# Attention ahead of two expert layers: the loading queue in another order, and one key mask copy on ScalarE's queue

### What is the reference?

```python
def _attn_ref(q, k, v, proj):          # q, k, v: (2, 8, 768, 64); proj: (64, 6)
    q_bits = (np.einsum('bhsd,dk->bhsk', q, proj) > 0).astype(np.int64)
    k_bits = (np.einsum('bhsd,dk->bhsk', k, proj) > 0).astype(np.int64)
    q_bucket = np.sum(q_bits * powers, axis=-1)
    k_bucket = np.sum(k_bits * powers, axis=-1)
    mask = q_bucket[:, :, :, None] == k_bucket[:, :, None, :]
    scores = scale * np.matmul(q, k.transpose(0, 1, 3, 2))
    scores = np.where(mask, scores, -1000000000.0)
    ...                                # softmax over the keys
    return np.matmul(attn, v)
def reference(...):
    attn_out = _attn_ref(q, k, v, proj)
    x = attn_out.transpose(0, 2, 1, 3).reshape(B * S, H * D)     # (1536, 512)
    x = _moe_ref(x, w_in, w_out)       # (g = h * sigmoid(1.702 h)) @ w_out, 512 -> 2048 -> 512
    return _moe2_ref(x, ...)           # top-2 of 8 experts, 512 -> 1024 -> 512, relu
```

### What was edited?

In each turn p of the SyncE loop, the sums of pair p-2 are stored and reloaded ahead of the first head's parts instead of behind them; the load of k for pair p+1 comes right behind that of q, ahead of the first head's query mask, instead of behind all of the second head's copies; the second head's query parts go before its key parts, with a semaphore for each. The first head's key mask rows are copied by ScalarE's own queue, right behind the instruction that scales the key bits. What waited for all copies of a head or pair now waits for the parts or masks that it needs.

```diff
             def load_k(p):
-                at_least(sp, asm_a, 128 * p)
-                at_least(sp, asm_b, 128 * p)
+                at_least(sp, k_low, p)
                 at_least(sp, pair_scaled, p - 2)
                 sp.dma_start(KF[:, :], kt[p]).then_inc(k_loaded, 16)
...
             def masks_a(p):
                 sp.wait_ge(bits_ready, 2 * (p + 1))
-                place(QB[0], SHARE, BITS, mask_rows(0, 0), asm_a)
-                sp.wait_ge(keys_ready, 2 * (p + 1))
-                place(KB[0], SHARE, BITS, mask_rows(0, 1), asm_a)
+                place(QB[0], SHARE, BITS, mask_rows(0, 0), masks_a_in)
 
-            def all_b(p):
+            def parts_b(p):
                 at_least(sp, s_ready, 2 * QT * p)
-                ... (six parts and two masks of the second head, all on asm_b)
+                ... (three query parts on asm_bq, then three key parts on asm_bk)
+            def masks_b(p):
+                sp.wait_ge(keys_ready, 2 * (p + 1))
+                place(QB[1], SHARE, BITS, mask_rows(1, 0), masks_b_in)
+                place(KB[1], SHARE, BITS, mask_rows(1, 1), masks_b_in)
 
-            def spread_sums(p):
+            def store_sums(p):
                 sp.wait_ge(sums_turned, p + 1)
                 sp.dma_start(sums[p], TURNED[0:2 * QT, :]).then_inc(sums_stored, 16)
+            def load_sums(p):
                 sp.wait_ge(sums_stored, 16 * (p + 1))
+                at_least(sp, k_low, min(p + 3, PAIRS))
                 for n, rows in enumerate((A, C)):
                     sp.dma_start(RSP[rows, :]..., sums[p:p + 1, ...].to_broadcast([D, QT, P])).then_inc(sums_loaded, 16)
...
             for p in range(PAIRS):
+                if p >= 2:
+                    store_sums(p - 2)
+                    load_sums(p - 2)
                 parts_a(p)
-                if p >= 2:
-                    spread_sums(p - 2)
                 if p:
                     load_v(p)
                 if p + 1 < PAIRS:
                     load_q(p + 1)
+                    load_k(p + 1)
                 masks_a(p)
-                all_b(p)
-                if p + 1 < PAIRS:
-                    load_k(p + 1)
+                parts_b(p)
+                masks_b(p)
                 if p % 2 == 0 and p // 2 + 1 < CPE:
                     load_chunk(0, p // 2 + 1, w_in[:, 0:F], w_out, 0, 0)
...
             def split_qk(p):                      # GpSimd
-                pool.wait_ge(asm_a, 128 * p)
-                pool.wait_ge(asm_b, 128 * p)
+                pool.wait_ge(asm_a, 96 * p)
+                pool.wait_ge(asm_bq, 48 * p)
                 ... (QHI, QLO)
                 pool.wait_ge(k_loaded, 16 * (p + 1))
+                pool.wait_ge(asm_bk, 48 * p)
                 ... (KHI, KLO)
...
+            def key_masks(p):                     # ScalarE
+                at_least(act, s_ready, 2 * QT * p - QT)
+                act.wait_ge(keys_ready, 2 * (p + 1))
+                rows = slice(K_ROWS, K_ROWS + BITS_OF)
+                act.dma_start(KB[0][D:SHARED, :].bitcast(F32), BITS[rows, :]).then_inc(keys_a_in, 16)
...
                     key_bits(2 * (p + 1) + 0)
                     key_bits(2 * (p + 1) + 1)
+                    key_masks(p + 1)
...
                 if j == 0:                        # TensorE, a head's first unit
-                    pe.wait_ge(asm_b if n else asm_a, 128 * (h // 2 + 1))
+                    ... (n: asm_bq, asm_bk, masks_b_in; else: asm_a, masks_a_in, keys_a_in, each of pair h // 2)
```

More of the change, by code:

```diff
@@ L279, in build @@
         asm_a = sem("asm_a")
-        asm_b = sem("asm_b")
+        asm_bq = sem("asm_bq")
+        asm_bk = sem("asm_bk")
+        masks_a_in = sem("masks_a_in")
+        masks_b_in = sem("masks_b_in")
+        keys_a_in = sem("keys_a_in")
         s_ready = sem("s_ready")
@@ L452, in masks_a @@
                 sp.wait_ge(bits_ready, 2 * (p + 1))
-                place(QB[0], SHARE, BITS, mask_rows(0, 0), asm_a)
-                sp.wait_ge(keys_ready, 2 * (p + 1))
-                place(KB[0], SHARE, BITS, mask_rows(0, 1), asm_a)
-            def all_b(p):
[L458 to L466, removed]
-            def spread_sums(p):
+                place(QB[0], SHARE, BITS, mask_rows(0, 0), masks_a_in)
+            def parts_b(p):
+                at_least(sp, s_ready, 2 * QT * p)
+                place(QA[1], C, QHI, C, asm_bq)
+                place(QB[1], A, QHI, C, asm_bq)
+                place(QA[1], A, QLO, C, asm_bq)
+                place(KA[1], C, KLO, C, asm_bk)
+                place(KA[1], A, KHI, C, asm_bk)
+                place(KB[1], A, KHI, C, asm_bk)
+            def masks_b(p):
+                sp.wait_ge(keys_ready, 2 * (p + 1))
+                place(QB[1], SHARE, BITS, mask_rows(1, 0), masks_b_in)
+                place(KB[1], SHARE, BITS, mask_rows(1, 1), masks_b_in)
+            def store_sums(p):
                 sp.wait_ge(sums_turned, p + 1)
                 sp.dma_start(sums[p], TURNED[0:2 * QT, :]).then_inc(sums_stored, 16)
+            def load_sums(p):
                 sp.wait_ge(sums_stored, 16 * (p + 1))
+                at_least(sp, k_low, min(p + 3, PAIRS))
                 for n, rows in enumerate((A, C)):
@@ L500, in _ @@
                     load_q(p + 1)
+                    load_k(p + 1)
                 masks_a(p)
-                all_b(p)
-                if p + 1 < PAIRS:
-                    load_k(p + 1)
+                parts_b(p)
+                masks_b(p)
                 if p % 2 == 0 and p // 2 + 1 < CPE:
                     load_chunk(0, p // 2 + 1, w_in[:, 0:F], w_out, 0, 0)
-            spread_sums(PAIRS - 2)
-            sp.wait_ge(asm_a, 128 * PAIRS)
-            sp.wait_ge(asm_b, 128 * PAIRS)
+            store_sums(PAIRS - 2)
+            load_sums(PAIRS - 2)
+            sp.wait_ge(asm_a, 96 * PAIRS)
+            sp.wait_ge(asm_bq, 48 * PAIRS)
+            sp.wait_ge(asm_bk, 48 * PAIRS)
             sp.wait_ge(s_ready, UNITS - QT)
@@ L766, in _ @@
                 key_bits(m)
+            key_masks(0)
             def act_step(g):
@@ L887, in bits @@
                 dve.wait_ge(bits_psum, m + 1)
-                at_least(dve, asm_a, 128 * (m // 2))
-                at_least(dve, asm_b, 128 * (m // 2))
+                at_least(dve, masks_a_in, 16 * (m // 2))
+                at_least(dve, keys_a_in, 16 * (m // 2))
+                at_least(dve, masks_b_in, 32 * (m // 2))
                 dve.tensor_scalar(BITS[0:ROWS, half_cols(m % 2)], bank[0:ROWS, 0:HALF], 0.0, OTHER[0:ROWS, :],
@@ L1238, in scores @@
                 if j == 0:
-                    pe.wait_ge(asm_b if n else asm_a, 128 * (h // 2 + 1))
+                    if n:
+                        pe.wait_ge(asm_bq, 48 * (h // 2 + 1))
+                        pe.wait_ge(asm_bk, 48 * (h // 2 + 1))
+                    else:
+                        pe.wait_ge(asm_a, 96 * (h // 2 + 1))
+                    if n:
+                        pe.wait_ge(masks_b_in, 32 * (h // 2 + 1))
+                    else:
+                        pe.wait_ge(masks_a_in, 16 * (h // 2 + 1))
+                        pe.wait_ge(keys_a_in, 16 * (h // 2 + 1))
                 at_least(pe, e_ready, u - 1)
```

### Where does the old version spend its time?

The page is one execution under the profiler, slowest core; times in us unless marked ns, Lnnn a source line. Parts: engine busy times, 40 slices in busy tenths (PEclk is TensorE's granted clock), DMA queues, the critical chain, the costliest instruction groups (busy, mean ns, idle before and its releaser), DMA issues.

```text
span 974.9 us, 14460 instructions
## 1 busy us (share of the span) xinstructions
PE 904.9 (93%) x4928; PEld 776.6 (80%) x4928; DVE 411.0 (42%) x687; ACT 344.7 (35%) x639; POOL 520.8 (53%) x259
## 2 busy tenths in 40 slices
PE   3998999979999999999999729999999999999995
PEld 2997989979988887778777628888888888888884
DVE  3897989969832232222222474222222222222221
ACT  1886878868821221112111302222222222222220
POOL 1658476673486000000019139897939398894654
PEclk8998999989999999999999859999999999999999
DMA  8555665535571010001031421472313145141593
GB/s 211 155 122 156 163 154 163 130 104 137 191 275 62 0 39 6 1 1 43 2 116 57 162 97 55 146 287 70 147 67 150 63 154 194 59 169 44 163 237 55
DMA packets 47624, 112.24 MB, mean 115 GB/s; under 512 B 6325, under 2 KB 6409, under 8 KB 47562
## 3 DMA queue, kind: packets, MB, share of 16 engines
q1 hardware_dynamic: 35338, 85.66, 28.7%
q0 software_dynamic: 6176, 14.43, 6.1%
q10 hardware_dynamic: 6048, 11.27, 3.1%
HBM read 68.69 MB, written 24.42 MB: 96 GB/s over the span
## 4 chain that ended last, share of the span: by engine, by line
PE 79%; DMA 5%; DVE 5%; SPq 4%; POOL 2%; ACT 2%; issue 1%; POOLq 0%; ACTq 0%; DVEq 0%
PE H L1496 6%; PE H L1498 6%; PE Y L1517 6%; PE H L1497 6%; PE Y L1519 6%; PE Y L1518 6%; PE HP L1346 5%; PE HP L1348 4%; PE HP L1347 4%; PE O L1269 4%; PE PT L1255 4%; PE YP L1366 4%; PE YP L1367 4%; PE YP L1368 4%; SPq L430 4%; DMA KB<-BITS 4%
## 5 line engine op out<-in xcount | busy, mean ns | idle before, releaser
L563 POOL TENSOR_TENSOR W<-RAW,NIL 128x2048 fp32r<-128x2048 f32 (+1 forms) x44 | 144.8, 3291 | 243.5 <-DMA RAW<-in_w_dram 243.4
L615 POOL TENSOR_TENSOR W<-RAW,W 128x2048 fp32r<-128x2048 f32 (+1 forms) x44 | 184.9, 4202 | 3.5
L985 DVE TENSOR_TENSOR HP<-HP,SG 128x512 f32<-128x512 f32 x48 | 33.6, 699 | 166.7 <-ACT SG L791 166.7
L900 DVE TENSOR_TENSOR PLO<-PT,PHI 128x512 fp32r<-128x512 f32 x144 | 98.2, 686 | 10.6 <-ACT PHI L749 8.2
L1496 PE MATMUL H<-W,TXH 128*128 x248 | 99.9, 403 | 1.8 <-DVE TXL L1173 1.8
L1517 PE MATMUL Y<-W,THH 128*128 x248 | 99.4, 401 | 2.0 <-DVE THL L1179 2.0
L749 ACT ACTIVATE PHI<-PT 128x512 fp32r<-128x512 f32 x144 | 85.9, 597 | 38.3 <-PE PT L1255 36.5
L895 DVE TENSOR_REDUCE NMX<-SP 128x1 f32<-128x768 f32 x96 | 90.4, 942 | 20.8 <-PE SP L1245 20.8
L858 ACT ACTIVATE THH<-TH 128x512 fp32r<-128x512 f32 x62 | 33.7, 596 | 180.0 <-DVE STG L1184 161.5
L1498 PE MATMUL H<-W,TXL 128*128 x248 | 97.2, 392 | 0.0
L1497 PE MATMUL H<-W,TXH 128*128 x248 | 97.2, 392 | 0.0
(11 more groups left out here) (218 smaller groups left out, 1827.9 us busy)
## 6 DMA issues: line engine op xcount, KB each, us to landing
RAW<-in_w_dram SPq DMA_DIRECT2D x32, 1024.0 KB, 9.6
result_slots<-ZERO SPq DMA_DIRECT2D x1, 7936.0 KB
result_slots<-STG ACTq DMA_DIRECT2D x31, 256.0 KB, 2.8
RAW<-in_w_in_dram SPq DMA_DIRECT2D x4, 1024.0 KB, 8.0
RAW<-in_w_out_dram SPq DMA_DIRECT2D x4, 1024.0 KB, 6.7
QF<-in_qt_dram SPq DMA_DIRECT2D x8, 384.0 KB, 5.4
KF<-in_kt_dram SPq DMA_DIRECT2D x8, 384.0 KB, 3.1
VF<-in_vt_dram SPq DMA_DIRECT2D x8, 384.0 KB, 5.0
```

The lines of the kernel that those rows point to most:

```text
L563: pool.tensor_tensor(out, src, nil.to_broadcast(shape), ALU.add).then_inc(done, 1)
L615: pool.tensor_tensor(W[:, bass.ds(part + WPART + off, size)], RAW[slot * 2 + which][:, bass.ds(off, size)], W[:, bass.ds(part + off, size) ...
```

### What were the times without the change?

| what | value |
|---|---|
| time, median of 3 runs | 972.62 us (968.2 to 973.31) |
| profiled execution, its own time | 976.65 us |
| its span in the profile | 974.9 us |
| TensorE (PE) matmul busy | 904.9 us (93%) |
| VectorE (DVE) busy | 411.0 us (42%) |
| ScalarE (ACT) busy | 344.7 us (35%) |
| GpSimd (POOL) busy | 520.8 us (53%) |
| DMA packets of the hardware queue q1 | 28.7% of 16 engines' span |
| first and last score matmul begin | 19.9 us and 258.9 us |

### Did it help?

Run time went up by 1.0%.

The kernel after takes 980.3 us (median of 4 runs, 978.64 to 983.96) against 970.41 us of the kernel before (4 runs): ratio 1.0105, 95% interval 1.0060 to 1.0151. It is 1% slower, where 958 us was forecast.

What follows compares the result with a forecast made beforehand. TensorE was taken to bound the kernel. Stops (-11.7 us), clock (-5.6), pair 0's query mask (+1.5) and ScalarE's issues (+1.5) summed to -14.3 us, giving 958 us, between 953 and 967.

Steps and rivals of the forecast that it cites:

- What bounds it: TensorE bounds the kernel; in the attention it stops almost only at a pair's first head, 16.1 us in four waits.
- All copies would land in time, so 11.7 us of stops would go: At the starts of pairs 2, 4 and 6, first-head copies land before TensorE wants them; 4.5, 2.1 and 5.1 us go.
- the 4.4 us that were left over: The remaining wait of TensorE, at pair 0, part of which was expected to get longer.
- this k load at pair 0 alone, as 1.5 us: At pair 0 the query mask goes behind the k load too; 1.5 us allowed as a loss.
- The clock would give back 5.6 us: Behind two of the stops the granted clock is 0.89, not 1.00; 2.8 us come back in each.
- ScalarE's slack would hide most of its issues, 1.5 of 7 us: ScalarE issues eight copies of about 0.88 us amid its exponentials; given some slack, 1.5 of 7 us is lost.
- The other side: The k load waits for GpSimd's scaling and blocks the masks; seven later pairs stop 3.9 us each, 988 us; slower: 0.07.

### Why was the prediction wrong?

The main cause: the change puts the next pair's k load, 384 KB, ahead of the first head's query mask (12 rows) in SyncE's queue, and the first score of every pair of heads waits for that mask. In four of pairs 1 to 7 TensorE stopped there until just after the k load had landed. With only that load put back behind the second head's masks the kernel took 970.9 us instead of 980.3 us, all stops of TensorE at first scores in pairs 1 to 7 were gone, and it was as fast as the kernel before (970.4 us). With the key mask copy back on SyncE's queue, the same move of the k load brought 987.0 us down to 970.7 us. The copy on ScalarE without the new order took 969.7 us: the order is what made the kernel slower.

That accounts for the loss of 10 us, not for the whole miss. With no stop left in pairs 1 to 7 the kernel still took 12.9 us more than the forecast of 958 us. In that run's trace ScalarE's issues cost 6.2 us, and a wait of VectorE for GpSimd, which the forecast did not have, 4.7 us against steps without it. Both are told below, with what stays open.

- *What bounds it.* It was said that TensorE bounds the attention, and that it stands still where a first head begins, because small mask copies lie in SyncE's queue behind large transfers. That was right in the main: with no stop left there, a pair took 29.7 us in place of 29.9 to 32.2 us, and TensorE was busy 97% of the time from 48 to 232 us.
- *All copies would land in time, so 11.7 us of stops would go.* This is the step that failed. (The size was also misread: of the 11.7 us of idle time, 10.2 us were such stops, and pair 0's own stop was 5.9 us and not the 4.4 us that were left over.) The stops were 10.2 us in three before and 8.3 us in four after. The reloaded sums had left the place ahead of the mask, but the k load, of the same size, had taken it: v, q and k were issued at 73.3, 74.3 and 75.5 us, the mask at 76.1 us, k landed at 82.05 us, and the score began at 82.33 us. With the k load behind the second head's masks the mask went out no longer ahead of need (4.3 us at pair 2 in both runs) and came in time. The forecast counted this k load at pair 0 alone, as 1.5 us, and that came true (a stop of 7.5 us for 5.9 us); but the same lines of code put it there in each of seven turns.
- *The clock would give back 5.6 us.* It came back only in part, where stops got shorter. The granted clock rose from 0.89 to 1.00 in 78 to 108 us, and from 0.89 to 0.95 in 200 to 232 us, and the steps just behind the stops got 1.0 us shorter in all. With no stops left in pairs 1 to 7 it was 1.00 from 48 to 232 us.
- *ScalarE's slack would hide most of its issues, 1.5 of 7 us.* A mis-sized term. Each issue takes 0.76 us in ScalarE's order, and the work that TensorE waits for comes 0.95 us later; one step from a unit of scores to the next grew from 1.95 to 2.85 us in each of seven pairs, 6.2 us in all. ScalarE is busy 25.2 of 30 us in such a stretch, and that was no slack for this chain. Still, the copy was not what made the kernel slower: on the old order it paid for itself (969.7 against 970.4 us), and on the new order the kernel was not faster without it (987.0 against 980.3 us, with runs that overlap).
- *A term that was missing.* GpSimd's split of the next queries now starts as soon as the three query copies of a second head have landed. In pairs 1 to 6 one of its split instructions, of the queries or of the keys, then runs when VectorE begins the reciprocals of the sums. These wait for that instruction to end (0.95 us for 0.16 us), and with the k load put back another such step grows from 2.35 to about 3.13 us. Before, that happened in pairs 2, 4 and 6; after, in pairs 1 to 6. It made 1.7 us between the two traces. With the split made to wait for all copies again, the steps were 2.35 us; that the kernel as a whole gets faster by it is not shown (968.8 us, which is 1.0006 of the runs of before beside it, the same ratio as without that wait).
- *The other side.* The forecast's way to a slower kernel named the right instruction with the wrong mechanism. It had the k load wait for GpSimd and block the masks, 988 us. The k load did not wait: at pair 2 it was issued at once behind q (75.45 us, q's issue ended at 75.35 us). Its transfer was the trouble, not its wait.
- *The base.* The rows of before came from one execution of 976.65 us, while 25 later ones ran from 961.7 to 977.5 us, with a median of 970.4 us. How long the stops are in an execution near that median was not traced, so of the 9.9 us between the medians only the 6.7 us between the two traces are accounted for. Of these, 2.3 us lie in the last layer: the granted clock was 0.67 from 584 to 594 us after, and 0.78 from 580 to 590 us before, and a wait of 1.3 us has no named end. Four of the six variants that were traced, with and without the copy on ScalarE, lose about as much there; its cause stays open.

### What carries over to other kernels?

When a small copy is late, list what is issued ahead of it in its queue, with bytes, before and after the change, for every turn of the loop. Taking one large transfer from ahead of it and putting another there gained nothing here; a load that is needed a whole turn later belongs behind the copy that the next score waits for. An issue moved to another engine can cost that engine its full length where its next instruction feeds the bounding engine (here 0.9 us for an issue of 0.76 us): price it at its whole duration unless the trace shows idle time right there.

### What was not expected of the hardware?

A tiny VectorE instruction from memory to memory was held until a GpSimd instruction ended: 0.77 to 1.34 us in each of pairs 1 to 6 after, 0.16 us where GpSimd was idle. After, and with the k load put back last, each of the six ended about 0.03 us after a GpSimd split instruction; with GpSimd's split made to wait for all copies, it took 0.16 us there. The reciprocal behind it took 0.19 us either way: in pair 1 after it ran from 57.07 to 57.26 us, inside GpSimd's `KHI` (56.97 to 58.43 us). The Trainium skill, page "SBUF — State Buffer", section "SBUF: two separate sides", says that VectorE and GpSimd share one pair of memory ports as an exclusive lock: a GpSimd instruction, or a VectorE instruction in a mode that uses both ports or with two inputs from that memory, holds it for the whole instruction, and the other blocks fully. The trace agrees for the tiny instruction, with the 0.03 us; which mode it ran in no run shows.

At four stops the first score, which waits for the copy of 12 rows, began 0.26 to 0.30 us after the k load had landed that was issued ahead of that copy. The Trainium skill, page "DMA: Bandwidth & Descriptors", section "Queues, rings and completion order", says that the queues of SyncE and ScalarE are each one ring on each of the same 16 DMA engines, consumed in ring order, and that completion is nevertheless not first in, first out. The trace agrees with the second: at pair 3 the score began 1.1 us before the k load had landed. The first fits the four stops, but no run here shows rings.
